# Gate rows shared with ScalarE, decay products moved between others in the opening, tile loops written out

**Profiler page.** How to read it: one execution, slowest core, us unless ns; L and a number is a source line. 1 busy time by engine, 2 the same in 40 slices (tenths; PEclk the granted TensorE clock), 3 DMA queues, 4 the chain that set the end, 5 groups by cost and what they waited for, 6 DMA issues and landing times.

```text
span 507.1 us, 9931 instructions
## 1 busy us (share of the span) xinstructions
PE 484.6 (96%) x3161; PEld 464.2 (92%) x3161; DVE 319.0 (63%) x647; ACT 212.7 (42%) x508; POOL 233.8 (46%) x250
## 2 busy tenths in 40 slices
PE   5998899999999999999999799999999999998996
PEld 4887889998999999998999799999899999997996
DVE  7585896757796484547887366437769622236663
ACT  1442436256535324236545222234654432235652
POOL 3540767536657134244657124331756622225673
PEclk9999999999999999999999899999999999999999
DMA  6778431123434670003435490002243420004562
GB/s 109 165 139 168 129 95 58 51 68 88 114 92 111 121 105 0 1 1 84 124 85 135 90 145 2 1 0 54 88 115 88 89 65 2 1 0 115 137 123 99
DMA packets 80735, 41.31 MB, mean 81 GB/s; under 512 B 51548, under 2 KB 80684, under 8 KB 80684
## 3 DMA queue, kind: packets, MB, share of 16 engines
q1 hardware_dynamic: 80684, 40.65, 35.3%
HBM read 38.67 MB, written 1.97 MB: 80 GB/s over the span
## 4 chain that ended last, share of the span: by engine, by line
PE 75%; DVE 9%; issue 8%; POOL 3%; ACT 2%; DMA 1%; ACTq 0%; DVEq 0%; POOLq 0%; SPq 0%
PE bank L984 36%; PE bank L992 17%; PE bank L995 8%; PE bank L948 2%; PE bank L936 2%; PE bank L912 1%; POOL w L845 1%; DMA shared<-in_moe_w_out 1%; PE bank L889 1%; PE bank L943 1%; POOL hidT L853 1%; PE bank L954 1%; PE bank L926 1%; PE bank L884 1%; PE bank L927 1%
## 5 line engine op out<-in xcount | busy, mean ns | idle before, releaser
L853 POOL TENSOR_TENSOR hidT<-hid,hidT 128x384 fp32r<-128x384 f32 x112 | 118.2, 1055 | 232.3 <-ACT hidT L513 232.0
L513 ACT CAST hidT<-hid 128x384 fp32r<-128x384 f32 x112 | 57.5, 514 | 135.7 <-DVE hid L741 94.1
L984 PE MATMUL bank<-x2T,win 128*128 128x384 f32 x512 | 100.2, 339 | 1.4 <-ACT x2T L554 0.8
L984 PEld LDWEIGHTS bank<-x2T,win 128*128 128x128 f32 x512 | 87.5, 188 | 3.2 <-issue 1.7
L735 DVE SCALAR_TENSOR_TENSOR u<-th,bank 128x384 f32<-128x384 f32 x48 | 26.6, 554 | 92.0 <-ACT th L535 92.0
L984 PE MATMUL bank<-xT,wg 128*128 128x384 f32 x384 | 75.7, 339 | 4.6 <-issue 2.8
L984 PE MATMUL bank<-xT,wv 128*128 128x384 f32 x384 | 77.3, 344 | 0.0
L984 PEld LDWEIGHTS bank<-xT,wg 128*128 128x128 f32 x384 | 66.3, 189 | 6.2 <-issue 5.1
L992 PE MATMUL bank<-w,hidT 128*128 128x320 f32 x384 | 68.4, 313 | 3.5 <-POOL w L845 3.5
L984 PEld LDWEIGHTS bank<-xT,wv 128*128 128x128 f32 x384 | 67.5, 191 | 1.2 <-DVE hid L741 0.3
L758 DVE TENSOR_SCALAR u<-bank,alpha_sb 128x384 f32<-128x384 f32 x64 | 39.4, 616 | 42.3 <-PE bank L984 41.6
(11 more groups left out here) (129 smaller groups left out, 638.2 us busy)
## 6 DMA issues: line engine op xcount, KB each, us to landing
shared<-in_moe_w_out SPq DMA_DIRECT2D x38, 320.0 KB, 5.1
shared<-in_moe_w_in SPq DMA_DIRECT2D x34, 256.0 KB
shared<-in_moe_w_in SPq DMA_DIRECT2D x34, 128.0 KB
q_in<-in_q SPq DMA_DIRECT2D x12, 160.0 KB, 4.4
k_in<-in_k SPq DMA_DIRECT2D x12, 160.0 KB, 4.6
v_in<-in_v SPq DMA_DIRECT2D x12, 160.0 KB, 4.3
o_in<-in_o_gate SPq DMA_DIRECT2D x12, 160.0 KB, 4.4
shared<-in_moe_w_gate SPq DMA_DIRECT2D x6, 256.0 KB
```

The lines of the kernel that those rows point to most:

```text
L513: a.copy(hidT[:, i % NH, 0], hid[:, i % 2]).then_inc(s_hid_hi, 1)
L853: gp.tensor_tensor(hidT[:, i % NH, 1], hid[:, i % 2], hidT[:, i % NH, 0].bitcast(F32), ALU.subtract).then_inc(s_hid_lo, 1)
L984: last = te.matmul(dst, w[:, blk, col:col + P], x[:, part, xb, :], start=(n == 0), stop=(n == len(terms) - 1))
```

**Old kernel.**

- runs (median, lowest to highest): 508.81 us (507.23 to 510.04), 3 runs
- profiled execution: 508.86 us
- its span, first to last instruction: 507.1 us
- mean granted TensorE clock in the span: 0.996
- TensorE, VectorE, ScalarE, GpSimd busy: 484.6, 319.0, 212.7, 233.8 us

**Computes.**

```python
for t in range(S):                      # B=2, H=8, S=768, D=40
    m_new = max(f[t] + m, i[t]); f_stab = exp(f[t] + m - m_new); i_stab = exp(i[t] - m_new); m = m_new
    C = f_stab * C + i_stab * outer(v[t], k[t]);  n = f_stab * n + i_stab * k[t]
    y[t] = sigmoid(o[t]) * (C @ q[t]) / maximum(abs(n . q[t]), 1)
x = y as 1536 tokens x 320
xn = x / sqrt(mean(x*x) + 1e-6) * rms_g
x = (silu(xn @ w_gate) * (xn @ w_val)) @ w_out          # 320 -> 1536 -> 320
h = x @ w_in; out = (max(h, 0) + alpha * min(h, 0)) @ w_out2   # 320 -> 2048 -> 320
```

**Change tried.**

- The bodies of the loops over tiles (all engines) and of SP's weight stream are written out, so that no engine branches.
- The gate rows have five parts. ScalarE copies the high part of b into `decay_lhs` in `rows` 0, and each third of `mrow` into `gt` in `rows` 1 to 3; VectorE rounds `mhi` from `mrow` itself and waits for these copies (`s_b_hi`, `s_m_tok`). Old part 5 is merged into part 4. `MARKS` counts one item fewer.
- In the opening `D0` and `D1` write the `GV` banks and `gates` an `ACC` bank. `OPENING` puts `qT`, `kT` of group 0 ahead of `gates`, and `D0`, `D1` of the next group between `state`, `inter` and `intra` of the group before. `KEEP` and `KEEP_GATE` have fewer idle products.
- `exp` for `gx` moves on ScalarE from `kT` to `D0`; `kw` on GpSimd from `kT` to `D0`; in the opening GpSimd makes both decay factors of the next group at `S`.
- `upd` and its mask are gone: C gets the bank's two diagonal halves by two additions in `inter`; what waited for `s_upd` waits for `s_C`.
- Constants: `decay_lhs`, `C` and `win` are filled by GpSimd behind its others (`s_const_late`), `identR` and `maskR` are copied by ScalarE, `mstack` comes first on VectorE.

```diff
-N_ROWS = G + 3
+N_ROWS = G + 2
...
+MARKS = [(0, 0), (5, 0), (34, 21), (35, 22), (37, 23), (38, 24), (57, 36), (58, 36), (68, 37), (69, 39), (71, 39)]
 def merged():
-OPENING = [a for a in ATT if a[0] != "xT"] + [("xT", G - 1)]
-for _g in range(G - 1):
-    OPENING.insert(OPENING.index(("intra", _g + 1)) + 1, ("xT", _g))
-KEEP = {("kT", 0): 4, ("xT", G - 1): 12}
+OPENING = [("rows", n) for n in range(N_ROWS)] + [("qT", 0), ("kT", 0), ("gates", 0), ("D0", 0), ("D1", 0)]
-    KEEP.update({("D1", _g): 2, ("S", _g): 1, ("state", _g): 1, ("inter", _g): 1, ("intra", _g): 2})
-        KEEP.update({("qT", _g): 2, ("kT", _g): 1})
-KEEP_GATE = 5
+        OPENING += [("qT", _g), ("kT", _g), ("norm", _g - 1)]
+    OPENING += [("S", _g)] + [("scale", _g - 1)] * (_g > 0) + [("state", _g)] + [("D0", _g + 1)] * (_g < G - 1)
+    OPENING += [("inter", _g)] + [("D1", _g + 1)] * (_g < G - 1) + [("intra", _g)] + [("xT", _g - 1)] * (_g > 0)
+OPENING += [("norm", G - 1), ("scale", G - 1), ("xT", G - 1)]
...
+KEEP = {("D0", 0): 3, ("D1", 0): 2, ("S", 0): 1, ("inter", G - 1): 2, ("xT", G - 1): 10}
+for _g in range(G):
+    KEEP[("intra", _g)] = 2
+    if _g:
+        KEEP[("kT", _g)] = 1
+        KEEP[("S", _g)] = 2
+KEEP_GATE = 2
...
+        def dbank(half, t):
+            return GV[half] if opening(t) else A[2 * half]
+        def gbank(t):
+            return ACC[0] if opening(t) else A[2]
...
-            with eng.Fori(1, NT - 1) as t:
+            for t in range(1, NT - 1):
             def stream(t):
-                with sp.Fori(0, J2 // 4 - 1) as m:
+                for m in range(J2 // 4 - 1):
-            with sp.Fori(1, NT - 1) as t:
...
+                    act.wait_ge(s_const_late, N_CONST_LATE)
+                    act.wait_ge(s_D_mm, BACK + 2 * G * t)
+                    act.wait_ge(s_b_row, BACK + t + 1)
+                    a.copy(decay_lhs[0:H, :], gt[0:H, :]).then_inc(s_b_hi, 1)
+                elif part <= G:
+                    at = slice((part - 1) * CH, part * CH)
...
+                    act.wait_ge(s_gate_step, GATE_STEPS * t + G + 2 * part)
+                    a.copy(gt[32:32 + H, at], mrow[:, at]).then_inc(s_m_tok, 1)
             def att(what, g, t):
-                if what == "qT":
+                if what == "rows":
...
-                    if g == 0:
-                        act.wait_ge(s_gexp_in, t + 1)
...
-                        a.activation(gx[:, :, :, :], gexp_in[:, :, :, :], ACT.Exp).then_inc(s_gx, 1)
                 elif what == "S":
                 elif what in ("D0", "D1"):
+                    if g == 0 and not half:
+                        act.wait_ge(s_gexp_in, t + 1)
...
+                        a.activation(gx[:, :, :, :], gexp_in[:, :, :, :], ACT.Exp).then_inc(s_gx, 1)
                     act.wait_ge(s_D_mm, BACK + 2 * n + half + 1)
-                    a.activation(dx[:, half], quad(A[2 * half]), ACT.Exp).then_inc(s_dx, 1)
+                    a.activation(dx[:, half], quad(dbank(half, t)), ACT.Exp).then_inc(s_dx, 1)
                 elif what == "scale":
...
+            a.copy(identR[:, :], ident[:, :]).then_inc(s_const_act, 1)
+            a.copy(maskR[:, :], maskF[:, :]).then_inc(s_const_act, 1)
...
-            vec.memset(decay_lhs[:, :].bitcast(F32), 0.0).then_inc(s_const_dve, 1)
-            vec.memset(C[:, :, :], 0.0).then_inc(s_const_dve, 1)
...
-            for r in (64, 96):
-                vec.memset(decay_lhs[r:r + H, :].bitcast(F32), 1.0).then_inc(s_const_dve, 1)
...
-            vec.memset(win[0:REM, :, NB, :].bitcast(F32), 0.0).then_inc(s_const_dve, 1)
...
-            vec.tensor_copy(identR[:, :], ident[:, :]).then_inc(s_const_dve, 1)
-            vec.tensor_copy(maskR[:, :], maskF[:, :]).then_inc(s_const_dve, 1)
             def rows(part, t):
...
                 elif part == G + 1:
...
-                    vec.tensor_copy(gt[32:32 + H, :], mrow[:, :]).then_inc(s_gate_step, 1)
+                    vec.tensor_copy(mhi[32:32 + H, :].bitcast(F32R), mrow[:, :]).then_inc(s_gate_step, 1)
-                    vec.tensor_copy(mhi[32:32 + H, :].bitcast(F32R), gt[32:32 + H, :]).then_inc(s_gate_step, 1)
-                    dve.wait_ge(s_D_mm, BACK + 2 * G * t)
-                    vec.tensor_copy(decay_lhs[0:H, :], gt[0:H, :]).then_inc(s_gate_step, 1)
-                else:
-                    dve.wait_ge(s_gate_step, step + 3 * G + 4)
-                    vec.tensor_scalar(mstack[64:64 + H, :], mhi[32:32 + H, :], -1.0, None, ALU.mult)
...
+                    vec.tensor_scalar(mstack[64:64 + H, :], mhi[32:32 + H, :], -1.0, None, ALU.mult).then_inc(s_gate_step, 1)
+                    dve.wait_ge(s_m_tok, G * (t + 1))
-                    dve.wait_ge(s_gate_step, step + 3 * G + 5)
+                    dve.wait_ge(s_b_hi, t + 1)
             def gates(t):
-                vec.tensor_copy(gt_tok[:, :], A[2][:, 0:2 * G * H + G * 40]).then_inc(s_gate_step, 1)
+                vec.tensor_copy(gt_tok[:, :], gbank(t)[:, 0:2 * G * H + G * 40]).then_inc(s_gate_step, 1)
...
+                    dve.wait_ge(s_state_mm, BACK + n + 1)
-                    vec.tensor_tensor(C[0:KP], C[0:KP], upd[0:KP], ALU.add).then_inc(s_C, 1)
+                    for half in range(2):
+                        own = slice(HP * half, HP * half + D)
+                        last = vec.tensor_tensor(C[own, half::2], C[own, half::2], heads(A[2])[own, half::2], ALU.add)
+                    last.then_inc(s_C, 1)
                 elif what == "intra":
...
-                elif what == "state":
-                    dve.wait_ge(s_state_mm, BACK + n + 1)
-                    dve.wait_ge(s_C, BACK + n)
-                    vec.tensor_tensor(upd[0:KP, :, :].rearrange("p (a b) d -> p a (b d)", b=2), heads(A[2])[0:KP].rearrange("p (a b) d -> p a (b d)", b=2),
-                                      mid(pairmask[0:KP, :, :].rearrange("p b d -> p (b d)"), KP, PAIRS, 2 * DA), ALU.mult).then_inc(s_upd, 1)
                 elif what == "norm":
...
+            gp.memset(decay_lhs[:, :].bitcast(F32), 0.0).then_inc(s_const_late, 1)
+            gp.memset(C[:, :, :], 0.0).then_inc(s_const_late, 1)
+            gp.memset(win[0:REM, :, NB, :].bitcast(F32), 0.0).then_inc(s_const_late, 1)
+            for n, r in enumerate((64, 96)):
+                pool.wait_ge(s_const_late, 3 + n)
+                gp.memset(decay_lhs[r:r + H, :].bitcast(F32), 1.0).then_inc(s_const_late, 1)
...
-                elif what in ("D1", "S") and g < G - 1:
+                elif what in ("D1", "S") and g < G - 1 and not opening(t):
-                elif what == "kT":
+                elif what == "D0":
+                elif what == "S" and opening(t) and g < G - 1:
+                    for half in range(2):
+                        decay(n + 1, g + 1, half)
                 elif what == "norm":
...
+            pe.wait_ge(s_const_act, N_CONST_ACT)
...
-                    keep(KEEP.get((what, g), 0))
+                    keep(KEEP.get((what, g), 0), ACC[2])
                 if what == "gates":
...
                 elif what in ("qT", "kT"):
...
-                    else:
...
+                    elif not opening(t):
+                        pe.wait_ge(s_gate_step, GATE_STEPS * (t + 1))
                     src, bank_ = (q_in, A[1]) if what == "qT" else (k_in, A[2])
...
-                    if half:
+                    if opening(t):
+                        pe.wait_ge(s_dx, 2 * n + half - 1) if g else None
+                    elif half:
-                    te.matmul(quad(A[2 * half]), decay_lhs[0:KQ, g * CH:(g + 1) * CH], decay_rhs[0:KQ, half::2, :], start=True, stop=False)
...
+                    te.matmul(quad(dbank(half, t)), decay_lhs[0:KQ, g * CH:(g + 1) * CH], decay_rhs[0:KQ, half::2, :], start=True, stop=False)
...
+                    if opening(t) and g:
...
-                            keep(KEEP_GATE)
+                            keep(KEEP_GATE, GV[1])
```

More of the change, by code:

```diff
@@ L240, in program @@
         s_const_dve = sem("s_const_dve")
+        s_const_act = sem("s_const_act")
+        s_const_late = sem("s_const_late")
         s_consts_in = sem("s_consts_in")
@@ L251, in program @@
         s_gates_set = sem("s_gates_set")
+        s_b_hi = sem("s_b_hi")
         s_b_split = sem("s_b_split")
+        s_m_tok = sem("s_m_tok")
         s_vals_rhs = sem("s_vals_rhs")
@@ L476, in _, with rows @@
                 act.sem_inc(held, BACK)
+            def rows(part, t):
+                if part == 0:
+                    act.wait_ge(s_const_late, N_CONST_LATE)
[4 more added lines that the diff above has]
+                    at = slice((part - 1) * CH, part * CH)
+                    act.wait_ge(s_gates_mm, BACK + t)
+                    act.wait_ge(s_gates_set, t)
+                    act.wait_ge(s_gate_step, GATE_STEPS * t + G + 2 * part)
+                    a.copy(gt[32:32 + H, at], mrow[:, at]).then_inc(s_m_tok, 1)
             def att(what, g, t):
                 n = G * t + g
-                if what == "qT":
+                if what == "rows":
```

(15 more changed lines are left out.)

31 lines of the change are left out of this document (15 added, 16 removed).

**Effect.** Faster: a run takes 0.6% less time than it did.

The changed kernel takes 505.69 us (median of 9 runs, 504.56 to 506.52) against 508.81 us in as many runs of the kernel before: a ratio of 0.994, 95% interval 0.992 to 0.996. The forecast was 504.3 us with a range of 501.6 to 507.0. The profiled execution took 505.64 us.

What follows compares the result with a forecast made beforehand. TensorE bounds the kernel, so only an earlier gate 0, the 2.8 us gap at the loop's jump and stalls in its stream count. Sum: 508.86 - 4.4 - 1.5 + 1.3 = 504.3 us, range 501.6 to 507.0.

Steps and rivals of the forecast that it cites:

- rival 3: Opening: clock falls in TensorE's wait ahead of the last transposes, 1.6 us come back, 505.8 us; chance 0.18.
- Loops written out: Tile boundary at the loop's jump: gap and half-speed stretch go, -4.4 us, bounds 0 and -4.4.
- Start of the opening: Constants moved to GpSimd and ScalarE: warm-up products start at about 5.5, -0.1 us, bounds -0.1 and +0.3.
- Opening: TensorE's opening up to gate 0: reordered, fewer idle products, gate 0 at 44.8, -1.5 us, bounds -0.5 and -2.5.
- Gate rows in the first tile: First tile's MLP: ScalarE's copies ahead of gate 3's tanh delay u and gate 4; in all +1.3 us, bounds 0 and +3.
- the moved gate product: First tile: gate product one MLP step forward meets TensorE before VectorE's vals, mhi and vals_rhs are done, +0.5 to 1 us.
- `gt_tok`: First tile's gate rows: TensorE's 0.6 us wait for it goes, -0.6 us.
- Second and third tile: Same gate-row chain in these tiles has 0.2 us of room: 0 taken, bound +0.3 us each.
- The clock in the opening: Same claim as rival 3: clock falls ahead of the last transposes, wait about 2.1 us, 505.8 us; chance 0.18.
- "issue" gap: TensorE gap with no releaser, 2.8 us at the jump; new ones would show the prediction wrong.
- rival 4: Written-out loops: straight code stalls as the jump did, no help, 508.7 us; chance 0.08.
- rival 2: Gate rows: ScalarE's waits cost their upper bound in the first tile, 0.3 in each other, 506.6 us; chance 0.12.

Runs made afterwards that it cites:

- e1: The kernel before with its loops over tiles and SP's two loops written out and nothing else: 504.25 us, ratio 0.993.
- e6: The changed kernel with e5's late ScalarE copies and e3's 22 idle products together: 503.0 us, ratio 0.989.
- e3: The changed kernel with 22 idle products in place of 10 ahead of the opening's last transposes: 504.20 us, ratio 0.993.
- e4: The changed kernel with 11 idle products added before gate 4 in the first tile: 506.27 us, ratio 0.996.
- e5: The changed kernel with ScalarE's copies for tiles 1 to 3 moved to row part 4, behind the tanh of gate 4: 503.65 us, ratio 0.991.
- e12: The changed kernel with GpSimd's splits of late w_val and w_out pieces left out, low parts filled with zeros: 504.33 us, ratio 0.990.
- e10: e6 with the idle products of the kernel before, except 22 ahead of the last transposes, new order kept: 504.25 us, ratio 0.992.
- e11: e6 with the opening's items in the order of the kernel before, idle products as in e6: 503.07 us, ratio 0.990.
- e7: e6 with ScalarE's two copies and the warm-up products waiting for the first ten constants only: 501.04 us, ratio 0.987.
- e8: e6 with GpSimd making group 2's decay factors at kT of group 1, ahead of its power: 501.89 us, ratio 0.988.
- e9: e7 and e8 together: 501.26 us, ratio 0.987.

**Why the prediction was right.**

The time lies in the range and on the forecast side, 1.4 us above the point. The main term, the loops, was right in size and mechanism. The others were right in part. The first tile's term was 0.7 too large and the fall of the clock, 1.4, was not in the sum, so two misses cancel in part, which is luck. By mechanism rival 3 came true, and its 505.8 (by its own terms 505.9) is nearer to 505.69 than the forecast. Step by step:

- *Loops written out, -4.4.* Shown by e1 alone (-4.1 against its own runs of the kernel before, -4.6 against those of the result) and by the boundary's 6.0 us. The Trainium skill's rule on taken branches (Runtime: NRT & Kernel Launch, Instruction fetch mechanics) fits the gap, and priced by it alone the gain would have been 2.8; the rest was the clock behind the gap, as the rows said.
- *Start of the opening, -0.1.* Wrong: the warm-up started at 6.15, not 5.5, beyond the bound of +0.3. VectorE's scans now run beside GpSimd's selects, which take 1.64 us instead of 1.20. It did not show in the sum because the twelve products then took 4.89 us, not 5.46 as in the earlier trace rows. In e6 they took 5.46, and S 0 stood at 16.0. The granted clock in the profile reads 1.00 during all of them, so why they differ between executions is not shown.
- *Opening, -1.5.* Measured -1.34, but 0.5 of it lies ahead of S 0, in those faster warm-up products. From S 0 to `gate` 0 the gain was 0.83 (29.92 against 30.75 us), where 1.25 was forecast. The five other profiled executions with this opening (e3, e4, e5, e6 and e12, of which e3 and e6 differ only in the idle products ahead of the last transposes) start `gate` 0 between 44.83 and 45.92, so that the profiled -1.34 is close to the forecast is in part luck. S stood at 15.03, 22.97 and 31.98 against 15.3, 23.4 and 32.7; the wait for the decay factors was 0.50 against 0.6; `hsum` 2 came at 39.26 against 39.05. e10 shows that the fewer idle products gained 1.9 us and the other edits lost some of it; e11 shows the new order worth little by itself where the clock holds.
- *Gate rows in the first tile, +1.3.* The wait at `gate` 4 grew by 0.87 (forecast 0.8), by the very chain named; e5 removes it. From `gate` 1 to the next tile's `gate` 0 the tile is only 0.63 us longer, not 1.3. The waits were no smaller than forecast. At full clock this stretch takes 118.3 us with the early copies (e3) and 116.6 with the late ones (e7, e8), so the copies cost 1.7 us, against 1.9 that the forecast had for them and the moved gate product together. It took 117.9 before the change, so the other edits gained 1.3 in this tile, where the forecast had 0.6 for `gt_tok`. Which of them did is not shown. The fall of the clock at `gate` 4 added 0.3. e12 shows that GpSimd's splits make the rows late in this tile, the only one that has them.
- *Second and third tile, 0 with a bound of 0.3 each.* Together 0.27 us longer than in e1, where only the loops are changed (234.34 against 234.07), and 0.27 each against e5, where the 0.2 us waits at the gate product are gone.
- *The clock in the opening*, a rival at 0.18, came true and is the step that failed: +1.38 us between `gate` 0 and `gate` 1, removed by e3. I gave the wait 2.1 us. It was 2.98, 1.41 more than before: TensorE finished `intra` 2 1.91 us sooner and VectorE's `hsum` only 0.97, which leaves 0.94, and two idle products fewer ahead of the last transposes leave the other 0.47. The forecast had 0.2 in place of 0.94. With the fall the sum reads -4.4 - 1.3 + 0.6 + 1.4 + 0.5 = -3.2, the measured one; of the 0.5, half is the second and third tile and half the last tile of this execution.

The written-out code brought no "issue" gap above 0.3 us (one of 0.27 at S of group 1, in the opening), so rival 4 fell; rival 2 reached a quarter of its price.

**What to carry to other kernels.**

Test the cheap part of a change alone: writing out the loops gave 4.1 to 4.6 us, and the rest of the change, which gained 1.3 us in the opening, lost that and 1.0 to 1.4 us more behind it. When idle products are taken out to shorten TensorE's path, count the wait that is left for the slower engine; speeding up TensorE alone turns work into a gap, and the gap's price comes afterwards, in half-speed products. A copy moved to an idle engine is free only if nothing that the critical engine needs is queued behind it. And a term that nets several effects tells little by its total: look for a run that takes one edit away, as e5 does here.

**What the runs showed of the hardware.**

- Waits of 1.57 and 1.78 us left the clock up in the kernel before, 2.8 and 2.98 lowered it; but 2.65 us lowered it in the changed kernel and not in e3, 2.69 did not in e9, 1.78 did in e6 and e10 and not in e5, e7 and e8, and a chain of waits up to 1.42 us in e11 was followed by 10 us at half clock. No single gap length separates the cases. Executions of e11 differ by up to 7.4 us, and the longer ones have the lower mean granted clock (0.985 against 1.000).
- What a fall costs depends on which engine sets the pace behind it: 1.3 to 1.6 us at `gate` 0 (4.15 to 4.42 us to `gate` 1 in the changed kernel, e4, e5 and e12, against 2.85 in e3 and e6), 1.6 behind `gate` 5 (e4, e12), 1.1 at `gate` 4 with the late copies (e6) and 0.3 there in the changed kernel, where TensorE would else have waited for VectorE.
- GpSimd's splits beside VectorE's two-input operations slow them (`gt` 1.64 us beside a split, 0.55 beside a fill), and it goes the other way too: the selects took 1.64 for 1.20 beside the scans and `gt`, while `gt` kept its 0.55. The Trainium skill (SBUF — State Buffer, SBUF: two separate sides) says that a GpSimd operation that doesn't read SBUF leaves the two-input ones alone; e12 agrees, 0.55 us with a fill of `w_out` running beside it.
